# The experts' second product for the last two token pairs as seven transposed block products

### Which function is being tuned?

```python
def _attn_ref(q, k, v, g_norm):            # 4 batches, 8 heads, 576 tokens, head size 64
    kv = np.einsum('bhsd,bhse->bhde', k, v)
    out = np.einsum('bhsd,bhde->bhse', q, kv)
    rms = np.sqrt(np.mean(out * out, axis=-1, keepdims=True) + 1e-06)
    return out / rms * g_norm

def _moe_ref(x, w_in, w_out, alpha):       # 2304 x 512, hidden 2048
    h = x @ w_in
    return (np.maximum(h, 0) + alpha * np.minimum(h, 0)) @ w_out

def _moe2_ref(x, w_gate, w1, w2):          # 8 experts, 512 -> 1024 -> 512
    P = softmax-like gates of x @ w_gate, 8 rounds of row and column scaling
    for e in range(8):
        out += P[:, e:e + 1] * (np.maximum(x @ w1[e], 0) @ w2[e])
```

### Which lines change?

For the second and third pair of the experts (units 56 to 119, 64 units) the second product is computed transposed and as seven block products as well: w2's two-by-two blocks (and four sums of them) are stationary, the gated hidden values (and four sums of them) stream as 384 columns. Each of the seven products has two output halves of three matmuls. M2 and M5 gather in PSUM over the whole pair; the other five are added into an SBUF accumulator by VectorE in every unit. The gate is multiplied into the hidden values ahead of the sums, from rows that are spread over the partitions by DMA. The factors of w2 are made during the first pair (units 24 to 55), stored in DRAM, and loaded back, 256 KB for each factor of each unit. At the end of a pair the transposed result is turned back by TensorE, 24 transposes a pair, copied by ScalarE and stored.

```diff
+FIRST_S = MLP_UNITS + EXPERTS * CHUNKS
+STAGE_UNITS = EXPERTS * CHUNKS
+DH2 = D // 2
+SECOND_ORDER = (M1, M2, M6, M5, M7, M4, M3)
+AT2 = {m: k for k, m in enumerate(SECOND_ORDER)}
+FACTOR_OF = {M1: 0, M2: 1, M3: 2, M5: 3, M7: 4, M4: 5, M6: 6}
...
+        eacc = sb("eacc", [P, 4, 2, BLK], F32, at=acc_at)
         w1h = sb("w1h", [P, 2, PRODUCTS, KW], F32R)
         w1l = sb("w1l", [P, 2, PRODUCTS, KW], F32R)
-        w2h = sb("w2h", [P, 2, 2, D], F32R)
-        w2l = sb("w2l", [P, 2, 2, D], F32R)
+        w2_at = cursor[0]
+        w2p = sb("w2p", [P, 2, 2, 2, D], F32R)
+        w2f = sb("w2f", [P, PRODUCTS, 2, DH2], F32R, at=w2_at)
         raw1 = sb("raw1", [P, 2, 2 * KT, P], F32)
+        raw2_at = cursor[0]
         raw2 = sb("raw2", [P, 2, 2, D], F32)
+        raw2_parts = sb("raw2_parts", [P, 2, 2, D], F32R, at=raw2_at)
+        ot = sb("ot", [P, 2, 2 * BLK], F32, at=raw2_at)
...
+            def store_factors(u):
+                ch, b = u - MLP_UNITS, u % 2
+                sp.wait_ge(w2_lo, u + 1)
+                sp.dma_start(w2c[ch, :, 0, :, :], w2p[:, b, :, 0, 0:DH2].bitcast(F32)).then_inc(w2_out[b], 16)
+                for h in range(2):
+                    sp.dma_start(w2c[ch, :, 1:3, h, :], w2p[:, b, h, 1, :].rearrange("p (k c) -> p k c", k=2).bitcast(F32))\
+                        .then_inc(w2_out[b], 16)
...
+            def load_factor(u, k):
+                v = chunk(u)
+                ch = v % STAGE_UNITS
+                if v >= 1:
+                    sp.wait_ge(b_done, 2 * PRODUCTS * (v - 1) + 2 * k + 2)
+                else:
+                    sp.wait_ge(y_done, TILES * (FIRST_S - 1 if k < 4 else FIRST_S))
+                sp.wait_ge(w2_out[ch % 2], 48 * (ch // 2 + 1))
+                sp.wait_ge(t2_out, 32 * (ch + 1))
+                sp.dma_start(w2f[:, k, :, :].bitcast(F32), w2c[ch, :, FACTOR_OF[SECOND_ORDER[k]], :, :]).then_inc(w2_in[k], 16)
...
+            for u in range(FIRST_S, UNITS + 1):
+                if u > FIRST_S:
+                    sum_low(u - 1, M6, s2r[:, :], 2)
+                    sum_low(u - 1, M3, graws[:, AT2[M3], 1, :], 3)
+                if u + 1 < UNITS:
+                    differences(u + 1)
+                if u == FIRST_S:
+                    weight_sums_low(u - 1)
+                if u < UNITS:
+                    gated_low(u, M1, g11r[:, :], 0)
+                if u + 1 < UNITS:
+                    first_low(u + 1)
+                if u < UNITS:
+                    gated_low(u, M2, g12r[:, :], 1)
+                    gated_low(u, M4, c22[:, :], 2)
...
+            def weight_sums(u):
+                ch = u - MLP_UNITS
+                r = raw2[:, u % 2]
+                b11, b12, b21, b22 = (r[:, j, i * DH2:(i + 1) * DH2] for j in range(2) for i in range(2))
+                dve.wait_ge(w2_lo, u + 1)
+                nc.vector.tensor_tensor(b11, b12, b11, ALU.subtract).then_inc(t2_ready, 1)
+                nc.vector.tensor_tensor(b12, b22, b12, ALU.subtract).then_inc(t2_ready, 1)
+                dve.wait_ge(t2_ready, 4 * ch + 1)
+                nc.vector.tensor_tensor(b22, b22, b11, ALU.subtract).then_inc(t2_ready, 1)
+                dve.wait_ge(t2_ready, 4 * ch + 3)
+                nc.vector.tensor_tensor(b21, b21, b22, ALU.subtract).then_inc(t2_ready, 1)
...
+            def gated_sums(u):
+                v = chunk(u)
+                s4 = graws[:, AT2[M3], 1, :]
+                dve.wait_ge(gg, 4 * v + 4)
+                if v == 0:
+                    dve.wait_ge(t2_out, 32 * STAGE_UNITS)
+                nc.vector.tensor_tensor(s1r[:, :], c21[:, :], c22[:, :], ALU.add).then_inc(ssum, 1)
+                dve.wait_ge(ssum, 4 * v + 1)
+                if v >= 1:
+                    dve.wait_ge(s_lo, 2 * (v - 1) + 1)
+                nc.vector.tensor_tensor(s2r[:, :], s1r[:, :], g11r[:, :], ALU.subtract).then_inc(ssum, 1)
+                dve.wait_ge(ssum, 4 * v + 2)
+                if v >= 1:
+                    dve.wait_ge(b_done, 2 * PRODUCTS * v)
+                else:
+                    dve.wait_ge(y_done, TILES * FIRST_S)
+                nc.vector.tensor_tensor(s4, g12r[:, :], s2r[:, :], ALU.subtract).then_inc(ssum, 1)
...
+            INTO = {M1: C11, M6: C12, M7: C22, M4: C21, M3: C12}
+            def evict(u, m, d=None):
+                v = chunk(u)
+                done = 2 * PRODUCTS * v + 2 * AT2[m]
+                j = INTO[m]
+                if d is None:
+                    src, dst = both_rolling(), eacc[:, j, :, :]
+                    dve.wait_ge(b_done, done + 2)
+                else:
+                    src, dst = rolling(d), eacc[:, j, d, :]
+                    dve.wait_ge(b_done, done + d + 1)
+                if first_chunk(v) and m != M3:
+                    if v == 0:
+                        dve.wait_ge(out_done, 16 * stores_before(1, 0))
+                    else:
+                        dve.wait_ge(out_turned, outs(stage_of(u) - 1, j))
+                    nc.vector.tensor_copy(dst, src).then_inc(e_taken, 1)
+                else:
+                    nc.vector.tensor_tensor(dst, src, dst, ALU.add).then_inc(e_taken, 1)
...
+            def step_s(u):
+                w = u - 1
+                v = chunk(u)
+                makes, uses = u < UNITS, u > FIRST_S
+                ends = uses and last_chunk(v - 1)
+                s = stage_of(u) + 1 if makes else None
+                made = before_last(u) if makes else None
+                if v >= 2:
+                    for d in range(2):
+                        evict(u - 2, M3, d)
+                if uses:
+                    gated_sums(w)
+                    evict(w, M1)
+                    gated_difference(w)
+                if makes:
+                    block_sum(u, 0, M2, side_bank(u), m1s[:, :], 1, side_bank(u))
+                    gating(u, C11, side_bank(u), g11r[:, :])
+                if not uses:
+                    weight_sums(w)
+                    take_rest(w, C22)
+                    take_sum(u, 0)
+                    take_sum(u, 1)
+                else:
+                    if ends:
+                        finish_block(w, M2, C11)
+                    sum_low(w, M5, s1r[:, :], 1)
+                    evict(w, M6)
+                    sum_low(w, M7, graws[:, AT2[M7], 1, :], 4)
+                for i in LATE_SUMS_AT.get(made, ()):
+                    factor_sum(s, i)
+                for i in LATE_SPLITS_AT.get(made, ()):
+                    factor_low(s, i)
+                if uses:
+                    for d in range(2):
+                        evict(w, M7, d)
+                else:
+                    take_sum(u, 2)
+                if makes:
+                    if v >= 1:
+                        dve.wait_ge(g_lo, 3 * (v - 1) + 3)
+                    else:
+                        dve.wait_ge(rest_lo, 2 * u)
+                    block_sum(u, 1, M7, chain_bank(u), m5s[:, :], 3, c22[:, :])
+                    gating(u, C22, c22[:, :], c22[:, :])
+                if ends:
+                    finish_block(w, M5, C22)
+                    finish_block(w, M5, C12)
+                if not uses:
+                    take_sum(u, 3)
+                if makes:
+                    block_sum(u, 2, M3, side_bank(u), u2s[:, :], 2, side_bank(u))
+                if uses:
+                    for d in range(2):
+                        evict(w, M4, d)
+                else:
+                    take_sum(u, 4)
+                if makes:
+                    gating(u, C12, side_bank(u), g12r[:, :])
+                    gating(u, C21, chain_bank(u), c21[:, :])
+                if not uses:
+                    take_sum(u, 5)
...
+            def second_block(u, k):
+                v, m = chunk(u), SECOND_ORDER[k]
+                fresh = m in (M1, M3) or (m in (M2, M5) and first_chunk(v))
+                pe.wait_ge(w2_in[k], 16 * (v + 1))
+                if m in (M1, M2, M4):
+                    pe.wait_ge(g_lo, 3 * v + {M1: 1, M2: 2, M4: 3}[m])
+                elif m in (M6, M3):
+                    pe.wait_ge(s_lo, 2 * v + (1 if m == M6 else 2))
+                else:
+                    pe.wait_ge(s13_lo, 2 * v + (1 if m == M5 else 2))
+                for d in range(2):
+                    if m in (M1, M2, M5) and v == 0:
+                        t = {M1: 0, M2: 2, M5: 4}[m] + d
+                        pe.wait_ge(y_taken, TILES * (sums_before(FIRST_S) - 1) + t + 1)
+                    elif m == M1:
+                        pe.wait_ge(e_taken, 8 * (v - 1) + 6 + d + 1)
+                    elif m in (M2, M5) and first_chunk(v):
+                        pe.wait_ge(ot_ready, outs(stage_of(u) - 1, C21 if m == M2 else C12))
+                    elif m == M6:
+                        pe.wait_ge(e_taken, 8 * v + 1)
+                    elif m == M7:
+                        pe.wait_ge(e_taken, 8 * v + 2)
+                    elif m == M4:
+                        pe.wait_ge(e_taken, 8 * v + 2 + d + 1)
```

(106 more changed lines are left out.)

297 lines of the change are left out of this document (270 added, 27 removed).

### What did one profiled run look like?

One profiled execution on the slowest core, in us unless ns is written; L12 is line 12 of the kernel. 1 busy time (PEld: TensorE's weight loads), 2 busy tenths in 40 slices (PEclk: granted clock), 3 DMA queues, 4 the chain that ended last, 5 costly groups with the idle time before them and its releaser, 6 DMA issues.

```text
span 1984.8 us, 26249 instructions
## 1 busy us (share of the span) xinstructions
PE 1963.6 (99%) x10402; PEld 1762.8 (89%) x10402; DVE 790.9 (40%) x1379; ACT 809.6 (41%) x1394; POOL 1161.5 (59%) x868
## 2 busy tenths in 40 slices
PE   7999999999999999999999999999999999999999
PEld 7888888898888888889888889888888888888888
DVE  4656556554454332233423333233442333323333
ACT  4744444444433343334443333443443433333332
POOL 2666566565656655666555666556666556666553
PEclk9999999999999999999999999999999999999999
DMA  9522222222222222222232222222223222222221
GB/s 235 127 64 64 64 64 64 65 65 63 64 64 65 82 67 64 64 64 68 81 96 64 64 64 74 76 64 64 64 64 102 79 64 65 64 64 80 70 64 43
DMA packets 174985, 146.44 MB, mean 74 GB/s; under 512 B 9728, under 2 KB 141840, under 8 KB 174864
## 3 DMA queue, kind: packets, MB, share of 16 engines
q1 hardware_dynamic: 174144, 144.74, 24.9%
q10 hardware_dynamic: 720, 0.03, 0.0%
HBM read 140.01 MB, written 4.72 MB: 73 GB/s over the span
## 4 chain that ended last, share of the span: by engine, by line
PE 97%; DMA 1%; DVE 1%; ACT 0%; issue 0%; SPq 0%
PE ps L1107 17%; PE ps L1106 17%; PE ps L1105 16%; PE ps L1077 15%; PE ps L1075 15%; PE ps L1078 15%; DMA qkv<-in_v 1%; PE ps L983 1%; PE ps L966 1%; PE ps L1113 0%; PE ps L997 0%; PE ps L1124 0%; SPq L361 0%; PE ps L951 0%; DVE acc L922 0%
## 5 line engine op out<-in xcount | busy, mean ns | idle before, releaser
L463 POOL TENSOR_TENSOR w1l<-raw,w1h 128x768 fp32r<-128x768 f32 x120 | 223.0, 1859 | 735.1 <-PE ps L1078 734.3
L1107 PE MATMUL ps<-w2h,hh 128*128 128x512 f32 x1440 | 571.9, 397 | 0.0
L1106 PE MATMUL ps<-w2l,hh 128*128 128x512 f32 x1440 | 569.2, 395 | 0.0
L1075 PE MATMUL ps<-ring_parts,w1h 128*128 128x384 f32 x1680 | 563.7, 336 | 3.5 <-DVE hh L781 2.8
L1078 PE MATMUL ps<-ring_parts,w1l 128*128 128x384 f32 x1680 | 562.0, 335 | 0.0
L1105 PE MATMUL ps<-w2h,hh 128*128 128x512 f32 x1440 | 561.1, 390 | 0.0
L602 ACT ACTIVATE hh<-ps 128x384 fp32r<-128x384 f32 x240 | 118.2, 492 | 614.9 <-DVE ps L793 493.3
L1075 PEld LDWEIGHTS ps<-ring_parts,w1h 128*128 128x128 f32 x1680 | 315.8, 188 | 35.5 <-issue 5.0
L1077 PE MATMUL ps<-x_parts,w1h 128*128 128x384 f32 x960 | 323.1, 337 | 0.0
L1107 PEld LDWEIGHTS ps<-w2h,hh 128*128 128x128 f32 x1440 | 270.1, 188 | 57.4
L1078 PEld LDWEIGHTS ps<-ring_parts,w1l 128*128 128x128 f32 x1680 | 315.5, 188 | 0.0
(11 more groups left out here) (106 smaller groups left out, 1769.6 us busy)
## 6 DMA issues: line engine op xcount, KB each, us to landing
raw<-in_moe_w SPq DMA_DIRECT2D x384, 256.0 KB, 3.4
raw<-in_moe_w_in SPq DMA_DIRECT2D x48, 256.0 KB, 3.8
raw<-in_moe_w_out SPq DMA_DIRECT2D x48, 256.0 KB, 3.0
qkv<-in_q SPq DMA_DIRECT2D x16, 288.0 KB, 10.1
qkv<-in_k SPq DMA_DIRECT2D x16, 288.0 KB, 9.5
qkv<-in_v SPq DMA_DIRECT2D x16, 288.0 KB, 11.5
out<-acc SPq DMA_DIRECT2D x12, 192.0 KB, 2.5
out<-acc SPq DMA_DIRECT2D x12, 128.0 KB, 2.4
```

Source lines behind the costliest of these rows:

```text
L463: nc.gpsimd.tensor_tensor(w1l[:, u % 2, B22:T1, :].rearrange("p m c -> p (m c)"), r[:, KW:4 * KW], w1h[:, u % 2, B22:T1, :].rearrange("p m ...
L1075: nc.tensor.matmul(bank, wh, xh, start=i in (M1, M2, M5) and kt == 0, stop=False, skip_group_check=True)
L1106: nc.tensor.matmul(ps[:, t, :], hi, wl, start=False, stop=False)
L1107: last = nc.tensor.matmul(ps[:, t, :], lo, wh, start=False, stop=closes_sum(u) and i == 1)
```

### How long did it take before?

| what | value |
|---|---|
| median time of three runs | 1982.2 us |
| span of the profiled execution | 1984.8 us |
| TensorE busy | 1963.6 us (99%), 10402 matmuls |
| VectorE busy | 790.9 us (40%), 1379 instructions |
| ScalarE busy | 809.6 us (41%) |
| GpSimd busy | 1161.5 us (59%) |
| chain of work that ended last | TensorE 97%, DMA 1%, VectorE 1% |
| DMA, mean over the span | 74 GB/s, queues' packets 24.9% of 16 engines |
| granted TensorE clock | 0.9 or more of full speed in every slice |

### Did it help?

Run time stayed within half a per cent, up by 0.31%.

The change made the kernel slightly slower: 1989.43 us median of 12 runs (1985.03 to 1994.98) against 1982.79 us before (12 runs), a ratio of 1.0031 with a 95% interval of 1.002 to 1.0042. The forecast was 1938 us.

A forecast was written before the change was run, and what follows sets the result against it. TensorE, busy 99% of the span, was taken to bound the kernel. The terms summed as 1982 - 63 + 4 + 2 + 3 + 10 = 1938 us, with 1921 to 1972 us in 8 of 10 cases.

The forecast's parts named there:

- TensorE's saving: Second product, units 56 to 119: 42 narrow matmuls instead of 36 wide save 0.99 us a unit, 63 us in all.
- Waits in a plain unit: Each unit of the new product: sums passing between engines and bank evictions cost 0.15 us of waiting, 10 us in all.
- At 566 ns and 957 ns that is 12.7 us: VectorE in every new unit: 19 instructions of 384 elements and two of 768 take 12.7 us of 14.7 us.
- Both fit: VectorE with 12.7 us and GpSimd with near 12 us of work fit in a unit of 14.7 us.
- Making the factors in units 24 to 55 falls on engines that idle there: First pair, units 24 to 55: making w2's factors uses idle engines, so no time was added.
- The factors' loads and stores: Factors come back as 1.8 MB a unit, about 90 GB/s net; DMA engines a quarter busy, so nothing counted.
- Transposes, tail and pair ends: 48 transposes at pairs' ends 4 us, longer tail 2 us, waits at first unit and pairs' ends 3 us.
- The way to be slower: VectorE's 12.7 us plus some 20 waits of 0.2 us set the unit: 16.7 us, about 2046 us; slower 0.09.

### Why was the prediction wrong?

A unit here is one step of the loop, two 128-wide columns of hidden values for one pair of token blocks. Units 24 to 55 belong to the first pair, 56 to 119 to the second and third, which have the new product. A plain unit makes nothing for the next pair; nine others (73 to 81) also make the sums of x that the next pair needs. C22 is one of the four blocks of hidden values, and its gating the VectorE instruction that multiplies it by its gate.

The main cause of the measured outcome: VectorE instructions that read both inputs from SBUF waited for GpSimd instructions, each for the whole one that ran. Every unit of the new product has seven such VectorE instructions among 21, and units 24 to 55 already had one, and more where they make sums of x. The new work filled GpSimd's idle time, so they now meet it in nearly every unit, and TensorE waits for the evictions behind. With GpSimd's low part of w2's four sums left out (units 24 to 55) the kernel took 1976.06 us, and with its two wide low parts of w1 cut to 8 columns (units 57 on) 1953.45 us, against 1989.43 us as changed: 13 us and 36 us. They were not run together; if they add up they make about 1940 us. That this is near the forecast of 1938 us is chance, since other terms were off by 21 us. The instruction that set the plain units is the gating of C22: in four kernels it took 0.56, 0.9, 1.16 and 2.7 us, and a plain unit 14.58, 14.90, 15.33 and 16.73 us, while the other six stayed at up to 1.26 us in the mean in the fastest of the four. Cutting GpSimd's instructions also gives GpSimd time, and how the 36 us divide between this and the exclusion is not shown: with w2's low parts in pieces of 256 columns VectorE's low part of C22 fell from 2456 to 789 ns, but GpSimd came late by itself and the kernel took 1993.98 us.

- **TensorE's saving.** The forecast took 42 matmuls of 384 columns at 0.175 us for 36 of 512 at 0.232 us, 0.99 us a unit. Right in mechanism: with GpSimd's wide instructions out of the way the unit went from 15.64 to 14.58 us, 1.06 us.
- **Waits in a plain unit.** The forecast had 14.7 us and 0.15 us of waiting, 14.85 us. Measured: 14.90 us, of which 0.32 us is over the 14.58 us that TensorE takes without them. The sum fitted because two small errors cancelled and by luck of phase: with two low parts of VectorE cut to 8 columns, most plain units took 16.7 us and some up to 18.2 us.
- **"At 566 ns and 957 ns that is 12.7 us", "Both fit".** This step failed. The prices came from a kernel in which VectorE rarely met GpSimd. In the changed kernel instructions of the same size with both inputs in SBUF took up to 1257 ns in the mean, VectorE was busy 370 of 400 us, which is 14.0 us for each of the 26.4 units in it, and GpSimd 358 us, which is 13.6 us a unit where 12 was forecast. The nine units that also make sums of x took 15.62 us and gained nothing; with VectorE's two low parts cut they took 15.1 us, and without the wide GpSimd instructions 14.57 us.
- **"Making the factors in units 24 to 55 falls on engines that idle there".** This step failed with the largest single term: forecast 0, measured 17.0 us in the traces. GpSimd did idle there, but it idled where VectorE made the low part of C22, and at the end of the stage low parts of the sums of x. Filling the idle time took the first from 558 to 2456 ns and two of the others from 0.96 to up to 3.13 us; the last unit of the stage alone lost 4.5 us. Without GpSimd's new instruction the stage took 513.2 us instead of 528.5 us, with the stores cut to a sixteenth it took 526.9 us.
- **The factors' loads and stores.** Forecast to cost nothing, and the store side was shown: with only 8 of 128 partitions of the factors stored the kernel took 1990.51 us, the same. The loads were not tested by themselves; no wait of TensorE in the plain units names a DMA.
- **Transposes, tail and pair ends.** Forecast 4 + 2 + 3 = 9 us; measured 13.2 us at the end, 13.6 us at the crossing (the three units where the second pair ends and the third begins) and 3.2 us at units 56 and 57, 30 us. This term was mis-sized by 21 us. Of the crossing about 7 us is GpSimd's wide instructions (it fell from 58.3 to 50.7 us without them): TensorE's longest wait fell from 3.49 to 1.45 us, and its clock no longer fell to the 1.2 GHz level behind it. The other 7 us stay open. The end is a chain: six microseconds more in the last unit, where TensorE waits for parts with nothing to fill in, and seven more from the last eviction to the end of the span. That it is a chain was read from the trace and not tested by a run.
- **The way to be slower.** The forecast named VectorE as what could set the unit, by 20 waits of 0.2 us for other engines. VectorE was right; the form was not. The time stands inside VectorE's instructions and not between them.

The balance, by the traces: 46.6 us gained in 63 unit distances; given back 17.0 (factors made), 6.5 (the nine units with sums of x), 3.2 (first units), 13.6 (crossing), 13.2 (end), 53.5 us; 1.9 us less ahead of unit 24. That makes 5.0 us slower, and the spans differ by 5.1 us.

### What carries over to other kernels?

Before giving VectorE or GpSimd new work, list which VectorE instructions read both inputs from SBUF, and look at where GpSimd's instructions lie in time beside them; GpSimd's idle time is free only where no such instruction stands, and the highest price of one instruction, as these traces bear it out, is its own time plus the longest GpSimd instruction that it can meet (at most 2.8 us measured in a plain unit, of 0.56 and 2.4 us). When an instruction of unchanged size shows a longer duration after a change, lay the two engines' timelines side by side and compare the ends: an end that follows the other engine's end by always the same time is a wait (0.41 us here, in kernel after kernel). Look first at the instruction that stands ahead of what the bounding engine waits for; here the others could stay long at no cost. Count the pairs' ends and the end of the kernel as chains of their own, link by link, since nothing overlaps them; here a guess of 9 us stood for 30.

### What did the runs show of the hardware?

- With VectorE's own low parts cut to 8 columns, such an instruction with both inputs in SBUF took 0.56 and 0.73 us; 384 columns alone take 0.56. Each ended 0.03 us after the GpSimd instruction (0.73 and 0.74 us) that had begun ahead of it.
- Less work on VectorE made the kernel 100 us slower (2088.95 against 1989.43 us), by a shift of 0.5 us between two engines that repeated in nearly every plain unit.
- Behind a long wait TensorE's granted clock went to the 1.2 GHz level for a few microseconds: after an idle gap of 3.49 us at the crossing it was 0.50 from 1496 to 1498 us, and at the same place with a gap of 1.45 us it stayed at 1.00. Not every long gap did it: after one of 2.62 us at 1472 us it stayed at 1.00 too. With gaps of 1.8 us in unit after unit it fell in 11 of 46 plain units, which cost some 12 us.
- Cutting GpSimd's instructions short lets VectorE in early (2456 to 789 ns), but four pieces of 256 columns took 2.82 us for 2.41 us in one, and neither kernel with pieces was faster (1993.98 and 1995.56 us against 1989.43).
